# Wide table products, a residual added by VectorE, and last rows added by thirds

### What is the reference?

```python
# attention: 4 x 8 heads, 768 steps, head_dim 48
y[:, :, t] = einsum('bhd,bhde->bhe', rt, state + cur)
state = wt[..., None] * state + einsum('bhd,bhe->bhde', kt, vt)
...
# experts: N 3072 tokens, D 384, E 8, F 1024
out = x.copy(); xc = x[(x @ w_skip) > 0]
e_idx = argmax(xc @ w_gate); gate_w = softmax(xc @ w_gate)[e_idx]
for e in range(E):
    y[mask] = gate_w[mask, None] * (maximum(xc[mask] @ w1[e], 0) @ w2[e])
out[do_compute] = xc + y
...
# dense: 384 -> 2048 -> 384
h = x @ w_in
return (h * clip(h + 3, 0, 6) / 6) @ w_out
```

### Which lines change?

Four things. The tables' products are made wider: the 4 columns of TAB0 are repeated to 256, the 44 of TAB to 220, by reading the same values again; only the first copy is read afterwards, and the fills between the parts of TAB0 go. The residual is added by VectorE in the same instruction as the gate, straight from the product, for all tiles but the last; the last tile is written out behind the loop, keeps the separate gate and sum, and alone compares `to_col` for `in_group`. ScalarE copies the next tile's rows aside before it casts that tile's first weights, not behind. In the last stage's start the additions of the last rows go by third of the features, each finished before the next, where before all thirds finished at the end.

```diff
@@ -201,8 +201,8 @@
         RANK = psum[:, 0, 0:E * UNITS]
         COUNT = psum[:, 1, 0:E]
         GATE = psum[0:UNITS, 3, 0:P]
-        TAB0 = psum[:, 6, 0:FIRST]
-        TAB = psum[:, 7, 0:COLS]
+        TAB0 = psum[:, 6, :]
+        TAB = psum[:, 7, :]
         routing = phase
 
 
...
@@ -595,8 +596,7 @@
 
             def sums(t):
                 for i in range(SB):
-                    ready(pool, delta_done, t * SB + i)
-                    pool.sem_inc(turns, 1)
+                    ready(pool, delta_done, i)
                     at = bass.ds((t % 2) * SB + i, 1)
                     nc.gpsimd.tensor_tensor(yg[:, i:i + 1, :], delta[:, i:i + 1, :], x_keep[:, at, 0:DM], ALU.add).then_inc(yg_done, 1)
 
...
@@ -620,7 +620,6 @@
                 pool.sem_inc(turns, 1)
                 gather([x[:] for x in from_col])
                 gather_gates([x[:] for x in from_col])
-                sums(t)
                 scatter(t)
             places(last)
             pool.wait_ge(cols_done, last * (2 * SB) + SB)
...
@@ -784,7 +783,7 @@
             link(nc.vector.tensor_scalar(gate, gate, 1e-9, None, ALU.add))
             link(nc.vector.reciprocal(gate, gate), gate_done)
             dve.wait_ge(tab0_done, 1)
-            link(nc.vector.tensor_scalar(idx_first[:], TAB0, float(N), None, ALU.add), tables0)
+            link(nc.vector.tensor_scalar(idx_first[:], TAB0[:, 0:FIRST], float(N), None, ALU.add), tables0)
             half = UNITS // 2
             for i in (0, half):
                 u = slice(i, i + half)
...
@@ -809,10 +808,9 @@
 
             w1_part(0)
             dve.wait_ge(tab_done, 1)
-            nc.vector.tensor_scalar(idx_tab[:], TAB, float(N), None, ALU.add).then_inc(tables, 1)
+            nc.vector.tensor_scalar(idx_tab[:], TAB[:, 0:COLS], float(N), None, ALU.add).then_inc(tables, 1)
             x_part(0)
-            tiles = tiles_used(dve)
-            with dve.Fori(0, tiles) as t:
+            def tile(t):
                 for i in range(QH):
                     blk = slice(HB * i, HB * i + HB)
                     ready(dve, w2h_done, t * QH + i)
...
@@ -824,17 +822,29 @@
                                                    op0=ALU.max, op1=ALU.subtract).then_inc(hl_done, 1)
                 x_part(t + 1)
                 w1_part(t + 1)
-                dve.wait_ge(cols_done, t * (2 * SB) + SB)
-                for i in range(SB):
-                    nc.vector.tensor_tensor(in_group[:, i, :], to_col[i][:].bitcast(I32).to_broadcast([P, GT]), iota_p[:],
-                                            ALU.is_equal).then_inc(group_done, 1)
                 ready(dve, keep_done, t)
-                ready(dve, yg_done, t * SB + (-1))
+
+            def gate_of(t, i):
+                return x_keep[:, bass.ds((t % 2) * SB + i, 1), DM:DM + 1].rearrange("p o n -> p (o n)")
+
+            last = ahead_of_last(dve)
+            with dve.Fori(0, last) as t:
+                tile(t)
+                dve.wait_ge(sc_out, t * (16 * SB) + 16)
                 for i in range(SB):
                     ready(dve, gy_done, t * SB + i)
-                    nc.vector.tensor_scalar(delta[:, i, :], GY[i],
-                                            x_keep[:, bass.ds((t % 2) * SB + i, 1), DM:DM + 1].rearrange("p o n -> p (o n)"),
-                                            None, ALU.mult).then_inc(delta_done, 1)
+                    rows = x_keep[:, bass.ds((t % 2) * SB + i, 1), 0:DM].rearrange("p o n -> p (o n)")
+                    nc.vector.scalar_tensor_tensor(out=yg[:, i, :], in0=GY[i], scalar=gate_of(t, i), in1=rows,
+                                                   op0=ALU.mult, op1=ALU.add).then_inc(yg_done, 1)
+            tile(last)
+            dve.wait_ge(cols_done, last * (2 * SB) + SB)
+            dve.sem_inc(dve_turns, 1)
+            for i in range(SB):
+                nc.vector.tensor_tensor(in_group[:, i, :], to_col[i][:].bitcast(I32).to_broadcast([P, GT]), iota_p[:],
+                                        ALU.is_equal).then_inc(group_done, 1)
+            for i in range(SB):
+                ready(dve, gy_done, last * SB + i)
+                nc.vector.tensor_scalar(delta[:, i, :], GY[i], gate_of(last, i), None, ALU.mult).then_inc(delta_done, 1)
 
             for i in range(SB):
                 dve.wait_ge(dhi_done, i + 1)
...
@@ -982,12 +992,12 @@
                     ready(act, hp_done, t * QH + i)
                     nc.scalar.activation(h_hi[:, blk, :].rearrange("p k t -> p (k t)"), HP[i], ACT.Relu).then_inc(hh_done, 1)
                 x_part(t + 1)
-                w1_part(t + 1)
                 free(act, yg_done, t * SB + (SB - 1), SB)
                 for i in range(SB):
                     act.wait_ge(xg_in[i], t * 16 + 2 * 16)
                 act.wait_ge(gate_in, t * (16 * SB) + 2 * 16 * SB)
                 keep(t + 1)
+                w1_part(t + 1)
 
             def split_x(g, at, turned):
                 for k in range(KD):
...
@@ -1025,7 +1035,7 @@
 
 
             for i in range(SB):
-                ready(act, delta_done, tiles * SB + (i - SB))
+                ready(act, delta_done, i)
                 nc.scalar.copy(d_hi[:, i, :], delta[:, i, :]).then_inc(dhi_done, 1)
             ready(act, w1l_done, tiles * KD + (KD - 1))
             split_block(0)
...
@@ -1171,12 +1181,14 @@
             fill(3)
 
             def piece(dst, v, i):
-                return pe.matmul(dst, pos_oh[:, i, :], v[:, i, :], start=(i == 0), stop=(i == UNITS - 1))
+
+                times = BANK // 2 // v.shape[2]
+                wide = v[:, i:i + 1, :].to_broadcast([P, times, v.shape[2]])
+                return pe.matmul(dst[:, 0:times * v.shape[2]].rearrange("p (r c) -> p r c", r=times), pos_oh[:, i, :], wide,
+                                 start=(i == 0), stop=(i == UNITS - 1))
 
             for i in range(UNITS):
                 if i % CH == 0:
-                    if i:
-                        fill(1)
                     pe.wait_ge(pos_done, i // CH + 1)
                 ins = piece(TAB0, val_first, i)
             ins.then_inc(tab0_done, 1)
...
@@ -1231,7 +1243,7 @@
                         ins.then_inc(hp_done, 1)
                 transpose_g(t + 1)
                 for i in range(SB):
-                    free(pe, delta_done, t * SB + i, SB)
+                    free(pe, yg_done, t * SB + i, SB)
                     c = slice(i * P, (i + 1) * P)
                     for f in range(K1):
                         if i == 0 and f % HB == 0:
...
@@ -1283,17 +1295,15 @@
                 for i in range(GT // P):
                     pe.matmul(TP_FIRST[k][:, i * P:(i + 1) * P], x_in[:, i, k * P:(k + 1) * P], ident[:], is_transpose=True,
                               start=(i == 0), stop=False, skip_group_check=True)
-            pe.wait_ge(group_done, tiles * SB)
-            pe.sem_inc(pe_turns, 1)
-            for part, split_done in ((d_hi, dhi_done), (d_lo, dlo_done)):
-                for i in range(SB):
-                    pe.wait_ge(split_done, i + 1)
-                    final = part is d_lo and i == SB - 1
-                    for k in range(KD):
+            pe.wait_ge(group_done, SB)
+            for k in range(KD):
+                for part, split_done in ((d_hi, dhi_done), (d_lo, dlo_done)):
+                    for i in range(SB):
+                        if k == 0:
+                            pe.wait_ge(split_done, i + 1)
                         ins = pe.matmul(TP_FIRST[k], part[:, i, k * P:(k + 1) * P], in_group[:, i, :], start=False,
-                                        stop=final, skip_group_check=True)
-                        if final:
-                            ins.then_inc(tp_done, 1)
+                                        stop=part is d_lo and i == SB - 1, skip_group_check=True)
+                ins.then_inc(tp_done, 1)
             with pe.Fori(0, GROUPS - 1) as g:
                 group(g, True)
             group(GROUPS - 1, False)
```

More of the change, by code:

```diff
@@ L315, in build @@
         sp_turns = sem("sp_turns")
+        dve_turns = sem("dve_turns")
         gx_done = sem("gx_done")
```

### Where does the old version spend its time?

How to read it: one execution, slowest core, us unless ns; L and a number is a source line. 1 busy time by engine, 2 the same in 40 slices (tenths; PEclk the granted TensorE clock), 3 DMA queues, 4 the chain that set the end, 5 groups by cost and what they waited for, 6 DMA issues and landing times.

```text
span 716.0 us, 14067 instructions
## 1 busy us (share of the span) xinstructions
PE 693.3 (97%) x5011; PEld 597.8 (83%) x5011; DVE 446.7 (62%) x622; ACT 289.2 (40%) x529; POOL 168.6 (24%) x202
## 2 busy tenths in 40 slices
PE   5989898999999999999999999999999999999998
PEld 4777787779999999988888888888888888888886
DVE  6999999976788888887564334433443443344332
ACT  1324243431655555565544333433333342334332
POOL 9644444313466666630000000000000000000000
PEclk9999999997999999999999999999999999999999
DMA  8988887154466665644332100400040031001001
GB/s 338 358 295 308 295 296 286 68 206 150 148 226 237 224 237 216 222 146 147 107 70 68 21 0 0 88 0 0 0 88 0 0 72 16 0 0 44 1 1 44
DMA packets 56383, 89.93 MB, mean 126 GB/s; under 512 B 35427, under 2 KB 42271, under 8 KB 51109
## 3 DMA queue, kind: packets, MB, share of 16 engines
q1 hardware_dynamic: 46304, 74.03, 31.2%
q10 hardware_dynamic: 7236, 9.67, 3.8%
q0 software_dynamic: 2816, 5.88, 2.4%
HBM read 73.07 MB, written 17.32 MB: 126 GB/s over the span
## 4 chain that ended last, share of the span: by engine, by line
PE 83%; DVE 10%; issue 4%; POOL 1%; ACT 1%; ACTq 0%; DVEq 0%; POOLq 0%
PE psum L1210 24%; PE psum L1212 24%; PE psum L1211 24%; PE psum L1117 3%; DVE attention L648 3%; DVE attention L667 2%; DVE attention L684 2%; DVE attention L675 1%; PE psum L1174 1%; PE psum L1066 1%; PE psum L1145 1%; PE psum L1206 1%; PE psum L1129 1%; PE psum L1076 1%; PE psum L1047 1%
## 5 line engine op out<-in xcount | busy, mean ns | idle before, releaser
L867 DVE SCALAR_TENSOR_TENSOR last<-last,psum 128x512 f32<-128x512 f32 x96 | 66.0, 688 | 145.1 <-ACT last L1008 145.1
L1008 ACT ACTIVATE last<-psum,three 128x512 f32<-128x512 f32 x96 | 66.2, 689 | 151.2 <-PE psum L1212 151.2
L1210 PE MATMUL psum<-xT_hi,wm_hi 128*128 128x512 f32 x288 | 112.1, 389 | 1.0 <-DVE xT_lo L852 1.0
L1212 PE MATMUL psum<-xT_hi,wm_lo 128*128 128x512 f32 x288 | 112.0, 389 | 0.0
L1211 PE MATMUL psum<-xT_lo,wm_hi 128*128 128x512 f32 x288 | 112.0, 389 | 0.0
L1210 PE MATMUL psum<-g_hi,wm_hi 128*128 128x512 f32 x288 | 112.0, 389 | 0.0
L1211 PE MATMUL psum<-g_lo,wm_hi 128*128 128x512 f32 x288 | 112.0, 389 | 0.0
L1212 PE MATMUL psum<-g_hi,wm_lo 128*128 128x512 f32 x288 | 112.0, 389 | 0.0
L871 DVE TENSOR_TENSOR g_lo<-last,g_hi 128x512 fp32r<-128x512 f32 x96 | 66.5, 693 | 67.3 <-ACT g_hi L1011 67.3
L1011 ACT CAST g_hi<-last 128x512 fp32r<-128x512 f32 x96 | 59.7, 622 | 75.2 <-DVE last L867 75.2
L1210 PEld LDWEIGHTS psum<-xT_hi,wm_hi 128*128 128x128 f32 x288 | 54.1, 188 | 12.8 <-issue 1.6
(11 more groups left out here) (160 smaller groups left out, 1183.7 us busy)
## 6 DMA issues: line engine op xcount, KB each, us to landing
experts<-w_in_dram SPq DMA_DIRECT2D x17, 1536.0 KB, 6.8
attention<-wrkv_dram SPq DMA_DIRECT2D x24, 1024.0 KB, 7.2
attention<-wrkv_dram SPq DMA_DIRECT2D x24, 260.0 KB, 4.1
last<-wm_in_dram SPq DMA_DIRECT2D x16, 384.0 KB, 3.2
xa_dram<-attention ACTq DMA_DIRECT2D x24, 192.0 KB, 2.6
xb_dram<-attention ACTq DMA_DIRECT2D x24, 192.0 KB, 3.2
x_in<-xb_dram SPq DMA_DIRECT2D x60, 64.0 KB, 2.3
out_dram<-last SPq DMA_DIRECT2D x5, 768.0 KB, 3.8
```

The lines of the kernel that those rows point to most:

```text
L867: nc.vector.scalar_tensor_tensor(out=g6[i], in0=rel[i], scalar=6.0, in1=FP[i], op0=ALU.min, op1=ALU.mult).then_inc(g6_done, 1)
L1008: nc.scalar.activation(rel[i], FP[i], ACT.Relu, bias=three[:, 0:1]).then_inc(rel_done, 1)
L1210: pe.matmul(dst, a_hi, b_hi, start=first, stop=False)
L1212: return pe.matmul(dst, a_lo, b_hi, start=False, stop=last)
```

### How fast was the old version?

| what | value |
|---|---|
| median of 3 runs | 718.29 us |
| the profiled execution's own time | 718.06 us |
| its span | 716.0 us |
| TensorE busy (PE) | 693.3 us, 97% |
| VectorE busy (DVE) | 446.7 us, 62% |
| ScalarE busy (ACT) | 289.2 us, 40% |
| GpSimd busy (POOL) | 168.6 us, 24% |
| mean granted TensorE clock | 0.993 |
| routing ends, first product of the expert loop | 179.07 us |
| VectorE has split the last tile's low parts (L841) | 317.80 us |
| first product of the last stage | 320.98 us |

### What was expected?

TensorE was taken to set the time wherever the change acts: 718.3 - 2.0 (tables) - 1.0 (start of the last stage) = 715.3 us, with the other moves at 0. The range was 714.0 to 717.2 us.

### Did it help?

Run time stayed within half a per cent, down by 0.46%.

The changed kernel took 715.36 us, the median of 8 runs (715.12 to 718.63); the kernel before, run beside it, 718.49 us (8 runs, 718.0 to 721.17). The ratio is 0.9954, 95% interval 0.9938 to 0.997, so the change makes the kernel faster by about 0.5%. Beside the experiments, in later measurements, the kernel before took 719.89 us (24 runs, 715.48 to 721.78) and 720.67 us (7 runs); why it spreads so is part of what follows. The profiled execution took 715.88 us.

The account below looks back on a forecast made before the run.

Parts of the forecast that it names:

- What I priced at zero: Expert loop: residual add to VectorE, comparisons only for the last tile, earlier copy of kept rows; counted 0, as TensorE never waits.
- the tables' gain: Token-place tables: wide products hold the upper clock, second table takes about 2.7 us, first tile's transposes move about 2.0 us.
- 3 to 3.5 us early: Transposes of the first gathered rows: how much earlier they could start by TensorE's work alone.
- The thirds: Start of last stage: first third read while eight other products run, covering TensorE's 1.04 us wait; counted 1.0 us.
- late gates: Every tile: gates land late, delaying high and low weights 0.4 us for each of 8 tiles, clock falling: 720.5 us; slower 0.03.

### Why the time was right and some of its reasons were not

**What the change gains, and its main cause.** The main cause is that TensorE's clock stays up through the two tables of token places, in a loop over expert tiles whose scatters do not run into a weight load. Both halves are needed. With 4 and 44 columns the granted clock fell to 0.50 for about 10 us (24 products of 44 columns took 5.29 us); with 256 and 220 columns it holds 1.00 and the second table takes 2.96 us. The expert loop is reached earlier, and the last stage's first transposes come 146.80 us after the first table was read, not 149.26: 2.46 us. But with the wide tables alone the kernel took 721.34 us, slower than before.

**What I priced at zero.** I argued that the residual's move to VectorE and the earlier kept copy (ScalarE's copy of a tile's rows, which frees the gather buffer) take away only work that nobody waits for, because TensorE never waited in the loop. That step failed. It reads the slack of the profile before as if it stayed when TensorE is early. It doesn't: with wide tables alone GpSimd's scatter of a tile (issued at 202.28) shares the DMA engines with the 1536 KB load of the down weights, w2 (issued at 202.56). The scatters then land a median 7.0 us after their issue instead of 2.9, and GpSimd's round of columns, gathers, sums and scatter takes 17.89 us where TensorE needs 17.07. That TensorE waited for gathered rows is seen in the waits (4.0 us in the loop and 1.2 for the last stage's rows), and with the w2 load held until the scatter had landed, nothing else changed, the kernel took 715.58 us. Wide tables and the earlier kept copy took 715.80 us; the whole change without the earlier copy took 715.24 us (with the 0.3 us that the thirds bring, below). So each of the two moves, which I had at 0, is worth over 5 us once the tables are wide, and the second adds nothing to the first.

**The kernel before fell into both rounds already.** A mean clock of 0.995 or more leaves at most some 7 us at the lower level (my estimate: 2 x 0.005 x 716), 0.990 some 14. With little of it the kernel before mostly ran into the same slow round: 15 of 17 such runs took 720.67 us or more, against 717.9 to 720.3 in the runs with 0.990 or 0.993. With the residual on VectorE and the earlier copy, but narrow tables, it took 715.5 to 716.21 us in the first case and 719.21 and 719.37 at 0.990. So the two moves are worth about 5 us or nothing, by whether TensorE is early. The waits in the slow runs of the kernel before were not recorded, so that this is the same round is inferred from the clock and the time. It also makes the measured gain depend on how the kernel before fell: its medians were 718.49, 719.89 and 720.67 us in three sets of runs.

**Where the tables' gain is cut short.** I said that TensorE would be 3 to 3.5 us early and that the next gather would leave 2.0 of it, since the kept copy ahead of that gather waits for the gates (each token's factor, gathered beside its row). That was right in its mechanism and close in size: the first transposes came 3.14 us earlier by the profile (3.8 counted from the first table), the second ones waited 0.22 and 0.82 us for the gather, and 2.46 us were left. With tile 1's first weights held until the gates had landed, the kept copy came at 175.68 instead of 180.11 and the kernel took 714.27 us, 1.1 us under the changed kernel. The gates were late because they shared the DMA with that load.

The Trainium skill, "DMA: Bandwidth & Descriptors", section "Queues, rings and completion order", states that each DMA engine goes round the queues that have work, a packet at a time; by that a small transfer beside a large one is stretched. The traces agree with the direction (7.0 us against 2.9 for a scatter), and none shows the turns themselves.

**The thirds.** I counted 1.0 us for finishing the addition of the last tile's rows, ahead of the last stage's products, a third of the features at a time: the first third is copied and split while eight additions run, and TensorE's wait of 1.04 us is covered (8 x 0.23 is 1.8 us, not the 1.9 that I wrote). This term was too large: it brought 0.3 us. Alone in the kernel before the thirds did remove the whole wait, and the first product came 0.95 us earlier; but the thirds come ready 0.9 us apart, TensorE has 0.69 us of products for each, and the next weights are split behind them. By the 24th product 0.33 us was left. In the changed kernel it was 0.29 by either mark. There 0.45 us of the wait stayed, because the stage's first weights landed 3.9 us after their issue, and ScalarE waited 0.46 us for them; with the kept copy back behind they were in time, that wait was gone, and the 24th product came 0.02 us earlier. What made them land late is open, and it cost next to nothing. The price was taken for the first wait and not for what TensorE needs next.

**Why the sum came out.** The sum was 2.0 for the tables and 1.0 for the thirds; the profiles show 2.46 and 0.29, and the measured 718.49 - 715.36 = 3.1 us. The time was right, in part by luck: one term was half a microsecond small, the other 0.7 large, and two moves at 0 each kept the kernel from a round 5.8 us slower. The prediction did not know the condition on which the first term hangs. It named late gates as the way to a slower kernel; the one that the runs found was late scatters.

### What carries over to other kernels?

When a change makes the bounding engine early, follow the round of every helper that is paced by a DMA, and ask which large load its small transfers meet at the new time: "no wait in the profile before" is a statement about one alignment, and two alignments here lie 5.8 us apart. When you price a wait that a change removes, follow the bounding engine some twenty instructions on: here 0.95 us gained at the first product was 0.33 at the 24th. A wait that holds a large load until a small, urgent transfer has landed cost nothing here and twice gave over a microsecond. And where runs of one kernel fall into groups, sort them by granted clock before averaging them, and look in the profile at where the clock was down.

### What did the runs show of the hardware?

**The clock falls while TensorE is busy.** In the kernel before TensorE is busy 3.48 of 3.50 us during TAB0 (162.8 to 166.3), in 4-column products with fills between, and the granted clock falls right after it:

```profile
165.00:166.00 1.00, 1.00 (x11) 1.00 (x11) 0.77 (x3) 0.00 (x0) 0.00 (x0) 1.00 0.00 2
166.00:167.00 1.00, 1.00 (x7) 0.85 (x8) 0.52 (x2) 0.26 (x1) 0.00 (x0) 0.83 0.00 0
167.00:168.00 1.00, 1.00 (x6) 1.00 (x6) 0.96 (x2) 0.00 (x0) 0.46 (x1) 0.50 0.05 12
```

A busy engine in the profile is thus no sign that the clock will hold. Nor does it always fall there: with these same products and fills, but the second table wide, one run of five had a mean clock of 1.000. In the profile after the change it fell at 18.0 us, at the end of a wait of 1.72 us, and stayed down for 3.4 us, where in the profile of before it held after a wait of 0.85 at the same place:

```profile
17.95 1.94 PE L1127 MATMUL psum<-attention 128*64 128x128 f32 x16 [1.72 <-DVE attention L683]
```

And the wider product is nearly free at clock 1.00: 24 pieces of 4 columns with three pairs of fills ran from 162.82 to 166.3, 24 of 256 columns without fills from 163.45 to 167.0.

**A split on VectorE that lasts 3.3 us.** VectorE's split of w2 takes 0.96 us, but once in a tile 3.3 us, in the kernel before, where GpSimd's adds run beside it:

```profile
302.19 3.30 DVE L819 TENSOR_TENSOR w_lo<-experts,w_hi 128x768 fp32r<-128x768 f32 x1
...
302.82 1.84 POOL L601 TENSOR_TENSOR experts<-delta,experts 128x384 f32<-128x384 f32 x2
```

After the change, with the adds gone from the loop, the longest of the 32 is 0.959 us. The Trainium skill, "SBUF — State Buffer", section "SBUF: two separate sides", says that a VectorE instruction with two inputs in SBUF and a GpSimd one that reads SBUF lock each other out of a shared pair of ports, and that the one that starts first has it for the whole instruction. The trace agrees that the two meet, but not in that detail: the split is recorded 0.63 us ahead of the adds and is the one held up, and it loses more (2.3 us) than the adds take (1.84). In the kernel before the w2 load waits for the last of these splits. By the same tile's split with the wide tables alone (low part done 1.9 us after ScalarE's cast began, not 3.1) I estimate that the stall put the load 1.2 us later, to 206.08, behind the scatter of 204.33: a stall that nobody waited for may have helped to keep the loop in its good round. No run tested that.
